# Grouping the products with V, and moving the hash-bit products, in a fused attention and mixture-of-experts kernel

**Profiler page.** The page is one execution under the profiler, slowest core; times in us unless marked ns, Lnnn a source line. Parts: engine busy times, 40 slices in busy tenths (PEclk is TensorE's granted clock), DMA queues, the critical chain, the costliest instruction groups (busy, mean ns, idle before and its releaser), DMA issues.

```text
span 865.5 us, 13123 instructions
## 1 busy us (share of the span) xinstructions
PE 808.1 (93%) x4815; PEld 654.9 (76%) x4815; DVE 506.9 (59%) x861; ACT 418.8 (48%) x684; POOL 253.7 (29%) x256
## 2 busy tenths in 40 slices
PE   7799999999997789999999838999999999999996
PEld 5566566666665779889989738788799897989795
DVE  6688777878868756566666266344265362636221
ACT  6677777777786544445554125143244251525110
POOL 2000000000002523334332306444456474536231
PEclk6899999999999899999999969999999999999999
DMA  6424322030004667676676406435275582545111
GB/s 193 178 74 143 124 77 98 27 149 23 26 2 139 202 201 242 227 236 237 234 240 211 170 7 207 143 97 184 76 243 169 170 275 79 159 146 159 51 38 37
DMA packets 50857, 123.19 MB, mean 142 GB/s; under 512 B 10689, under 2 KB 13505, under 8 KB 50656
## 3 DMA queue, kind: packets, MB, share of 16 engines
q1 hardware_dynamic: 36160, 87.22, 30.4%
q0 software_dynamic: 12032, 28.56, 10.2%
q10 hardware_dynamic: 2592, 6.44, 2.0%
HBM read 109.34 MB, written 17.92 MB: 147 GB/s over the span
## 4 chain that ended last, share of the span: by engine, by line
PE 82%; DVE 8%; DMA 5%; ACT 2%; issue 1%; POOL 0%; SPq 0%; POOLq 0%; DVEq 0%; ACTq 0%
PE ps L1338 27%; PE ps L1356 22%; PE ps L1146 9%; PE ps L1169 8%; PE ps L1155 7%; DMA raw<-in_moe_w 3%; PE ps L1384 3%; PE ps L1310 2%; PE ps L1200 2%; PE ps L1123 1%; DVE w_lo L1000 1%; DVE row_low L782 1%; DMA xm<-x_tokens,ids 1%; ACT w_hi L633 1%; PE ps L1280 1%
## 5 line engine op out<-in xcount | busy, mean ns | idle before, releaser
L633 ACT ACTIVATE w_hi<-raw 128x1024 fp32r<-128x1024 f32 x120 | 125.4, 1056 | 99.0 <-PE ps L1338 75.5
L1000 DVE TENSOR_TENSOR w_lo<-raw,w_hi 128x1024 fp32r<-128x1024 f32 x120 | 145.6, 1225 | 43.0 <-ACT w_hi L633 42.4
L1356 PE MATMUL ps<-xTm_hi,w_hi 128*128 128x224 f32 (+1 forms) x512 | 155.8, 304 | 2.9 <-ACT xTm_hi L621 2.9
L1356 PE MATMUL ps<-xTm_hi,w_lo 128*128 128x224 f32 (+1 forms) x512 | 155.7, 304 | 0.0
L1356 PE MATMUL ps<-xTm_lo,w_hi 128*128 128x224 f32 (+1 forms) x512 | 155.7, 304 | 0.0
L1338 PE MATMUL ps<-w_hi,hT_hi 128*128 128x512 f32 x320 | 129.1, 403 | 1.5 <-DVE hT_lo L1011 1.5
L1338 PE MATMUL ps<-w_hi,hT_lo 128*128 128x512 f32 x320 | 125.5, 392 | 0.0
L1338 PE MATMUL ps<-w_lo,hT_hi 128*128 128x512 f32 x320 | 125.2, 391 | 0.0
L782 DVE TENSOR_REDUCE row_low<-ps 128x1 f32<-128x768 f32 x96 | 91.7, 955 | 44.9 <-PE ps L1146 44.3
L1146 PEld LDWEIGHTS ps<-K,Q 128*128 128x128 f32 (+1 forms) x384 | 68.2, 198 | 59.0 <-issue 35.7
L505 ACT ACTIVATE probs<-ps,exp_in 128x768 f32<-128x768 f32 x96 | 95.1, 991 | 18.6 <-DVE exp_in L786 18.5
(11 more groups left out here) (225 smaller groups left out, 1107.9 us busy)
## 6 DMA issues: line engine op xcount, KB each, us to landing
raw<-in_moe_w SPq DMA_DIRECT2D x128, 512.0 KB, 4.8
rows_K<-in_k SPq DMA_DIRECT2D x7, 768.0 KB, 4.5
rows_Q<-in_q SPq DMA_DIRECT2D x7, 768.0 KB, 6.1
v<-in_v SPq DMA_DIRECT2D x8, 384.0 KB, 3.4
out<-xr ACTq DMA_DIRECT2D x1, 3072.0 KB, 16.4
x_sb<-x_tokens SPq DMA_DIRECT2D x12, 256.0 KB, 5.0
x_tokens<-x_sb ACTq DMA_DIRECT2D x1, 1536.0 KB, 5.1
x_tokens<-x_sb ACTq DMA_DIRECT2D x2, 768.0 KB, 4.7
```

Source lines behind the costliest of these rows:

```text
L633: a.activation(w_hi[E % 2][:, c, :], raw[:, c % RING, :], ACT.Copy).then_inc(split_hi, 1)
L1000: v_.tensor_tensor(w_lo[E % 2][:, c, :], raw[:, c % RING, :], w_hi[E % 2][:, c, :].bitcast(f32), ALU.subtract).then_inc(split_lo, 1)
L1356: last = te.matmul(ps[:, n % UP_BANKS, j * TW + PAD:(j + 1) * TW], w_[par][:, kk, f], x_[:, kk, PAD:TW], start=(kk == 0 and m == 0), stop= ...
```

**Old kernel.**

- time, median of 3: 869.43 us (869.26 to 869.64)
- the profiled execution's own time: 867.25 us
- its span in the profile: 865.5 us
- TensorE busy: 808.1 us (93%)
- VectorE, ScalarE, GpSimd busy: 506.9, 418.8, 253.7 us
- mean granted TensorE clock: 0.966
- share of the last chain by engine: PE 82%, DVE 8%, DMA 5%, ACT 2%

**Computes.**

```python
q_bits = (einsum('bhsd,dk->bhsk', q, proj) > 0)      # the same for k; 6 bits
bucket = sum(bits * 2 ** arange(6))
mask = q_bucket[:, :, :, None] == k_bucket[:, :, None, :]
scores = where(mask, scale * q @ k.T, -1e9)
attn = exp(scores - max(scores)); attn /= sum(attn)
x = attn @ v                                         # (2, 8, 768, 64)
x = _moe_ref(x, ...)                                 # top 1 of 8 experts
return _moe2_ref(x, ...)                             # top 2 of 8 experts
```

**Patch.** The products with V are done two key chunks at a time, in steps 1, 3 and 5 of the six, instead of two in step 1 and one in each of steps 2 to 5. The hash-bit products stay in steps 3 and 5 of a pair but come behind the transposes, directly ahead of the products with V, instead of between the scores and the transposes.

```diff
-        PV_AT = {1: (0, 1), 2: (2,), 3: (3,), 4: (4,), 5: (5,)}
+        BITS_AT = (3, 5)
+        PV_AT = {1: (0, 1), 3: (2, 3), 5: (4, 5)}
...
-                    if n + 1 < PAIRS and s in (3, 5):
-                        bits(n + 1, s // 2 - 1)
                     transpose_probs(n, s)
                     if n and s % QC == 1:
                         back(n - 1, s // QC)
+                    if n + 1 < PAIRS and s in BITS_AT:
+                        bits(n + 1, BITS_AT.index(s))
                     for kc in PV_AT.get(s % QC, ()):
                         if s >= QC:
                             times_v(n, 0, kc)
```

**Estimate beforehand.** TensorE was taken to bound the attention stage. Fewer borders (4.8 us) and shorter hash-bit products (2.0 us) save 6.8 us, waits cost 0.3: 869.4 - 6.8 + 0.3 = 862.9 us, between 860.3 and 867.0.

**Outcome.** New time over old: 0.9921, so faster.

The changed kernel takes 861.78 us (median; 859.94 to 866.04) against 869.35 us before; the ratio is 0.9921 with a 95% interval of 0.9892 to 0.9951, so 4 to 9 us are saved, 7.6 by the medians. The profiled execution took 866.04 us: its granted clock in the stretch from 30 to 60 us was 0.76, against 0.89 before, so its span hides most of the gain and is not used for the size (before, the profiled execution took 867.25 us). The stretches at a clock of 1.00 are compared instead.

A forecast was written before the change was run, and what follows sets the result against it.

The forecast's parts named there:

- The direction: Whole kernel: faster by over 0.2% with chance 0.88, within 0.2% 0.07, slower 0.05.
- the bound: Attention stage: TensorE is the bound, busy 29.97 of 30.00 us, so shortening its stream shortens the kernel.
- the price of a border: Products with V on TensorE: each group pays 0.16 us at its borders; 15 x 2 x 0.16 = 4.8 us go.
- the waits: Short even and long odd attention steps: new waits cost only 0.3 us, as TensorE's work covers the 2.2 us score-to-exponential latency.
- The hash bits: Hash-bit products beside another narrow group: 0.64 us each instead of 0.78; fourteen save 2.0 us.
- The strongest counter-case: Transposes wait 0.3 us for ScalarE's PSUM bank in 30 short steps, borders save nothing: about 878 us; slower given 0.05.

**Why the forecast was right.**

The forecast was 862.9 us and the measurement 861.78. The direction and the bound held, but two terms, the price of a border and the waits, were wrong by nearly the same amount in opposite directions (4.5 and 4.7 us). That the sum fitted so well was luck.

Each pair of heads takes twelve steps, and the products with V of half of its query tiles are spread over six steps. Two such stretches are timed from one output product (`back`) to the next: the half with hash bits, from step 1 of a pair to its step 7, and the plain half, from step 7 to step 1 of the next pair. Times of groups and halves are read in the traces at a granted clock of 1.00.

**The main cause.** TensorE was full in the attention stage (29.97 of 30 us busy), and each group of products with 64 output rows that stands between full-width ones, the transposes and the scores, costs it time beyond its streaming. The change does the products with V in three groups per six steps in place of five. Two undisturbed steps of the last pair with both key chunks in one group take 4.41 us, with one chunk in each step 4.72. With the chunks kept in the same steps but apart, one ahead of the transposes, two steps take 4.68. So it is the number of groups and not the choice of the steps that saves, about 0.3 us each.

**The border was mis-sized.** The prediction counted 0.16 us for each merge, the difference of two short groups (0.80 twice) and one long (1.44). It left out that the transposes ahead of a group get longer too: 0.75 us when products with V follow, 0.58 when scores follow. Both kinds of step stood in the trace before (at 146.65 transposes followed by scores took 0.57 us). The true saving is 0.31 us, and 30 merges are worth 9.3 us, not 4.8.

**The hash bits: right size, wrong place.** The prediction let each of fourteen hash-bit products shrink from 0.78 to 0.64 us beside a product with V, 2.0 us in all. Moved alone they brought 0.31 us in each of the pairs 1 to 6, 0.15 to 0.16 for each product, 1.9 us; the whole kernel then had a ratio of 0.9976 (0.9952 to 1.0000). But the product itself still takes 0.78 us (122.48 to 123.26). What became shorter are the groups ahead: in step 3 the scores went from 0.90 to 0.81 us and the transposes from 0.81 to 0.75. Two of the fourteen, those of pair 0, have no product with V beside them.

**The two parts are not independent.** The prediction added them. The grouping alone gave a ratio of only 0.9984 (0.9966 to 1.0002): it makes step 4 short, and the second hash-bit product in step 5 then waits 0.78 us for VectorE to read the PSUM bank with the first one's result. The half with hash bits took 16.87 us against 16.74 before. Behind the transposes that product comes late enough but for about 0.16 us: with the grouping and this one product moved the half took 16.08 us, with both moved 16.00. So moving the hash bits is worth 0.31 us a pair without the grouping and 0.87 with it.

**Waits were taken for nearly nothing.** The prediction allowed 0.3 us in all, from one latency (score to exponential, 2.2 us, against over 3 us of TensorE's work). That latency did not bind in the halves read here. What bound is VectorE's queue: behind the emptying of the second transpose bank in steps 8 and 9 it computes the low parts of the next pair's Q rows, 0.95 us each, ahead of the next row minima. With steps 8 and 10 short it falls behind, and TensorE loses 0.25 us behind the transposes of step 10, where the next scores wait for the second low part itself, and 0.28 us within those of step 11, where the bank is not yet emptied. With the first low part computed a step earlier, in a gap of VectorE, the plain half took 14.04 us in place of 14.60; before the change it took 14.66. That is 0.56 us in each pair but the last, 3.9 us in seven. (Pair 5, whose plain half took 16.55 us before and after, loses its 0.61 us through VectorE's routing work as well; with the low part earlier it took 15.44.) In the half with hash bits 16.74 - 0.61 - 0.31 would be 15.82 us and 16.00 were measured, another 0.18 us in each of six pairs or 1.1 us. Of it 0.16 us is the rest of the wait for the first hash-bit product's bank: the transposes ahead of the second product take 0.94 us, those ahead of the first 0.78, and the second starts 0.10 us after VectorE's instruction has ended. No run removes that wait, so this part is read from the trace and not tested.

**The sum by the runs:** 9.3 + 1.9 saved, 3.9 + 1.1 given back, 6.2 us net. Measured are 7.6 us, with an interval of about 4 to 9.

**The strongest counter-case** was a transpose bank that ScalarE has not emptied in the short steps, and borders that save nothing, 878 us. Its first half was partly true (the bank is the one that VectorE empties, and the wait of 0.28 us comes once in a pair), its second half false.

The page "TensorE: Matmul & The Clock Gate" of the Trainium skill (The mechanism) says that TensorE can take a weight load ahead of running matmuls, into rows of the array that do not conflict or into a background buffer. The traces fit this as an explanation of the border, and do not prove it. In the trace after, behind transposes, the load of the next scores starts 0.03 us ahead of its matmul (137.72 against 137.75). After products with V it starts with it (both 140.77), and the load engine has then been idle for 0.60 us; the load of a product with V behind transposes also starts with its matmul (both 139.33), after 0.17 us of idle loading. No run here separates the weight load from another cost of the border.

**What to carry to other kernels.**

On a full TensorE, price a group of narrow products by comparing whole steps with and without it, since the group before it changes length too. When some steps are made shorter, follow every other engine's queue through them, not one latency: here waits, nearly all on VectorE, took back about 45% of the gain summed from the trace's steps (5.0 of 11.2 us). Two edits to one queue are tested alone and together, as the worth of one can depend on the other: here moving the hash bits brought 0.31 us a pair alone and 0.87 beside the grouping.

**What the runs showed of the hardware.**

- At a granted clock of 1.00, six transposes of 128 x 128 behind scores take 0.57 to 0.58 us to the next group when full-width scores follow and 0.75 to 0.78 when products of 64 output rows follow.
- A product with V of one key chunk inserted between scores and transposes lengthens the scores ahead of it from 0.80 to 0.89 us (with the two chunks apart, 249.42 to 250.31). Hash-bit products (32 output rows) there do the same, 0.81 to 0.90.
- Hash-bit products directly ahead of products with V still take 0.78 us to the next group, no less than ahead of transposes; what their move saves lies in the groups ahead, the scores (0.90 to 0.81 us) and the transposes (0.81 to 0.75).
- A wait on VectorE can stand in the profile as "issue": 0.78 us ahead of the second hash-bit product, which started 0.10 us after the end of the instruction that raises its semaphore.
